# Two matmul stages of a chunked attention recurrence, recut into 64-row tiles that fill two PSUM banks in turn

**Profiler page.** How to read it: one execution, slowest core, us unless ns; L and a number is a source line. 1 busy time by engine, 2 the same in 40 slices (tenths; PEclk the granted TensorE clock), 3 DMA queues, 4 the chain that set the end, 5 groups by cost and what they waited for, 6 DMA issues and landing times.

```text
span 927.4 us, 26344 instructions
## 1 busy us (share of the span) xinstructions
PE 850.8 (92%) x11117; PEld 809.3 (87%) x11117; DVE 609.8 (66%) x1219; ACT 411.3 (44%) x784; POOL 172.0 (19%) x191
## 2 busy tenths in 40 slices
PE   1769989979989989999798999999999999999998
PEld 1659879878879879989697899999999999999998
DVE  8988877867877878533476647757477564775522
ACT  2566346346336346343364255623466234652311
POOL 2360570561371480331000000000000000000000
PEclk9879999998999998999899999999999999999999
DMA  9751664664575573247940010002000020000000
GB/s 313 229 183 48 239 205 139 212 204 141 168 260 170 191 229 88 65 129 237 365 190 0 2 52 22 1 1 74 1 22 1 1 73 1 22 2 1 22 22 22
DMA packets 58677, 100.79 MB, mean 109 GB/s; under 512 B 28529, under 2 KB 40562, under 8 KB 54898
## 3 DMA queue, kind: packets, MB, share of 16 engines
q1 hardware_dynamic: 58562, 99.11, 32.5%
HBM read 76.40 MB, written 22.70 MB: 107 GB/s over the span
## 4 chain that ended last, share of the span: by engine, by line
PE 41%; DVE 9%; ACT 1%; issue 1%; DVEq 0%; ACTq 0%
PE psum L1406 19%; PE psum L1466 10%; PE psum L1432 8%; PE psum L1486 2%; DVE stats L1275 1%; PE psum L1502 1%; DVE res L1285 1%; DVE hid L1221 1%; DVE cv L1298 1%; DVE res L1266 1%; DVE cv L1296 1%; DVE tok L1277 1%; DVE xn L1210 1%; DVE gs L1216 1%; DVE res L1267 1%
## 5 line engine op out<-in xcount | busy, mean ns | idle before, releaser
L1406 PE MATMUL psum<-xn,w 128*128 128x384 f32 x640 | 125.2, 339 | 0.2 <-DVE xn L1210 0.2
L1406 PEld LDWEIGHTS psum<-xn,w 128*128 128x128 f32 x640 | 110.5, 189 | 1.1 <-issue 0.6
L1406 PE MATMUL psum<-xs,w 128*128 128x384 f32 x512 | 96.8, 342 | 5.7 <-PEq L1617 3.6
L1406 PEld LDWEIGHTS psum<-xs,w 128*128 128x128 f32 x512 | 91.1, 193 | 6.2 <-issue 6.2
L1432 PE MATMUL psum<-w,gs 128*128 128x320 f32 x576 | 90.0, 311 | 5.4 <-DVE gs L1216 5.3
L1432 PEld LDWEIGHTS psum<-w,gs 128*128 128x128 f32 x576 | 86.2, 188 | 7.2 <-DVE gs L1216 7.2
L744 PE MATMUL bank<-at,kb 64*64 64x64 f32 x1536 | 57.5, 252 | 33.8 <-DMA xi<-in_xi 19.2
L744 PEld LDWEIGHTS bank<-at,kb 64*64 64x64 f32 x1536 | 52.2, 162 | 38.8 <-DMA xi<-in_xi 19.2
L555 DVE TENSOR_TENSOR inv<-inv,outer 128x31 f32<-128x31 f32 (+15 forms) x186 | 64.9, 349 | 6.4
L457 POOL TENSOR_TENSOR xi<-xi,w_end 40x320 f32<-40x320 f32 x44 | 30.9, 721 | 203.9 <-DVE xi L580 169.7
L1296 DVE SCALAR_TENSOR_TENSOR cv<-hp,conv,cv 128x768 f32<-128x768 f32 x32 | 32.5, 1017 | 53.1 <-ACT cv L1107 53.1
(11 more groups left out here) (131 smaller groups left out, 1661.2 us busy)
## 6 DMA issues: line engine op xcount, KB each, us to landing
kb<-in_kb SPq DMA_DIRECT2D x24, 512.0 KB, 8.0
rt<-in_rt SPq DMA_DIRECT2D x12, 1024.0 KB, 8.3
w_in<-in_tables SPq DMA_DIRECT2D x13, 499.0 KB, 3.8
high_scratch<-w_in SPq DMA_DIRECT2D x13, 499.0 KB, 4.2
low_scratch<-w_in SPq DMA_DIRECT2D x13, 499.0 KB, 3.8
at<-in_a SPq DMA_DIRECT2D x6, 1024.0 KB, 5.1
zt<-in_vt SPq DMA_DIRECT2D x12, 512.0 KB, 9.2
w_in<-in_w SPq DMA_DIRECT2D x18, 260.0 KB, 4.6
```

The lines of the kernel that those rows point to most:

```text
L1406: last = mm(ps[bank][:, 0:HALF], a[:, 128 * f:128 * f + 128], y[:, HALF * half:HALF * (half + 1)], start=(i == 0), stop=(i == len(every) - 1))
```

**Old kernel.**

| what | value |
|---|---|
| median of 3 runs | 925.3 us (922.54 to 932.03) |
| span of the profiled execution | 927.4 us |
| TensorE matmul busy | 850.8 us (92%) |
| TensorE weight load busy | 809.3 us (87%) |
| VectorE busy | 609.8 us (66%) |
| ScalarE busy | 411.3 us (44%) |
| GpSimd busy | 172.0 us (19%) |

**Computes.**

```python
for t in range(S):                      # B, H, S, D = 4, 8, 768, 40
    y[:, :, t] = np.einsum('bhd,bhde->bhe', rt, state)
    Sa = np.einsum('bhde,bhe->bhd', state, at)
    state_decay = state * wt[:, :, None, :] - np.einsum('bhd,bhe->bhde', Sa, bt)
    state = state_decay + np.einsum('bhd,bhe->bhde', vt, kt)
x = moe(y transposed to (B, S, H * D))  # relu(x @ w_in), conv of 3, gate, @ w_out
return moe2(x)                          # real part of fft2, layer norm, relu MLP
```

**Patch.**

`st` and `pu` are each recut. `pu` was one matmul per head, 128 rows by 128 columns of `inv_t`, which held the inverses of both chunks with zero blocks off the diagonal; it is now one matmul of 64 rows per head and chunk, with 80 stationary and 64 moving columns, the two chunks into two different banks. `st` was one matmul of 128x128 stationary by 128 moving columns per pair of heads; it is now four matmuls of 64x64 stationary by 64 moving columns, again into two banks. `inv_t` loses its zero blocks and halves. A job of either kind now claims two banks at once and is no longer issued in portions; the job lists are reordered to fit. `score` is written with a stride of two heads. The number of PSUM drains of both stages is the same.

```diff
@@ attention_jobs
+            elif stage == "pu" and stage in DOUBLE:
+                out += [(stage, step, c, n[2]) for c in range(2)]
+            elif stage in DOUBLE:
+                out += [(stage, step, n[1], 2 * n[2] + k) for k in range(2)]
...
+DOUBLE = ("pu", "st")
...
-    inv_t = sb("inv_t", [128, HEADS, 2, C])
+    inv_t = sb("inv_t", [128, HEADS, C])
...
@@ vector, st
-                nc.vector.tensor_tensor(score[:, b * NH:(b + 1) * NH, :], bank,
+                slots_b = slice(b // 2 * 2 * NH + b % 2, (b // 2 + 1) * 2 * NH, 2)
+                nc.vector.tensor_tensor(score[:, slots_b, :], bank,
...
@@ scalar, pu
-                four = slice(b * NH + 4 * c, b * NH + 4 * c + 4)
-                nc.scalar.copy(pu[:, four, :, :],
-                               t[0:2 * D, :].rearrange("p (h c t) -> p h c t", c=2, t=C)).then_inc(drained[bank], 1)
+                nc.scalar.copy(pu[:, heads, c, :],
+                               t[0:2 * D, :].rearrange("p (h t) -> p h t", t=C)).then_inc(drained[bank], 1)
...
@@ tensor
+            if stage in DOUBLE:
+                other = (stage, g, 1, b) if stage == "pu" else (stage, g, c, b + 1)
+                bank_2, n_2 = place[other]
+                two, lasts = (t, ps[bank_2]), [None, None]
+                if n_2 > 1:
+                    pe.wait_ge(drained[bank_2], n_2 - 1)
...
@@ tensor, pu
-                for i in range(lo, hi):
-                    h = b * NH + 4 * c + i
-                    last = mm(t[0:2 * D, 128 * i:128 * i + 128], rhs[:, h, :], inv_t[:, h, :, :],
-                              start=True, stop=True)
+                for i in range(8):
+                    h = b * NH + i
+                    for cc in range(2):
+                        r = slice(C * cc, C * cc + C)
+                        lasts[cc] = mm(two[cc][0:2 * D, C * i:C * i + C], rhs[r, h, :], inv_t[r, h, :],
+                                       start=True, stop=True)
...
@@ tensor, st
-                for i in range(lo, hi):
-                    n = 4 * b + i
-                    last = mm(t[:, 128 * i:128 * i + 128], zt[:, c, n, :], rt[:, c, n, :, :], start=True, stop=True)
+                for i in range(8):
+                    n = 4 * b + i
+                    for half in range(2):
+                        for k in range(2):
+                            r, out = slice(C * k, C * k + C), slice(C * half, C * half + C)
+                            lasts[k] = mm(two[k][out, C * i:C * i + C], zt[r, c, n, out], rt[r, c, n, k, :],
+                                          start=True, stop=True)
```

More of the change, by code:

```diff
@@ L52 @@
 decays:2:0:0 gram:2:1:3 sub:1 sub:1 sub:1 gram:2:1:0 unsplit:1:0:0 split:2:0:0 halve:1 eye:2:0:0 mj:1:0:1 gram:2:0:2
-mj:1:0:0 gram:2:0:1 diag:1:0:0 mt:1:0:0 gram:2:0:3 mt:1:0:1 gram:2:0:0 sub:2 sub:2 sub:2 sub:2 pu:1:0:2 pu:1:1:2 sub:2
-pu:1:1:0 sub:2 pu:1:0:3 pu:1:1:1 pu:1:0:0 sub:2 sub:2 sub:2 pu:1:0:1 pu:1:1:3 weights:3:0:0 sub:2 sub:2 sub:2 sub:2
-sub:2 sub:2 sub:2
+mj:1:0:0 gram:2:0:1 diag:1:0:0 mt:1:0:0 gram:2:0:3 mt:1:0:1 gram:2:0:0 sub:2 sub:2 sub:2 sub:2 pu:1:0:0 sub:2 pu:1:0:1
+sub:2 pu:1:0:2 sub:2 sub:2 sub:2 pu:1:0:3 weights:3:0:0 sub:2 sub:2 sub:2 sub:2 sub:2 sub:2 sub:2
@@ L56 @@
 """
 STEP = """
[L58 to L71, removed]
+sat:0:0:0 ta:1:0:0 sat:0:0:1 sa:0:0:1 ta:1:0:1 tb:1:1:3 sa:0:0:0 scan:2:0:0 ta:1:0:3 ta:1:0:2 st:0:0:0 akv:1:0:0:0
@@ new lines @@
+akv:1:0:0 sa:0:0:3 tb:1:1:2 akv:1:0:1:0 akv:1:0:1 scan:2:0:2 xn:0:0:0 st:0:0:1 akv:1:0:2:0 akv:1:0:2 akv:1:0:3:0
+scan:2:0:3 sub:1 scan:2:0:1 sa:0:0:2 tb:1:1:1 tb:1:1:0 fetch:0 akv:1:0:3 xn:0:0:2 xn:0:0:1 xn:0:0:3 y:0:0:0:0 y:0:0:0
+y:0:0:1:0 y:0:0:1 sub:1 tb:1:0:0 tb:1:0:1 y:0:0:2:0 y:0:0:2 xt:0:0:1 tb:1:0:3 sub:1 halve:0 sat:0:1:1 sub:1 sub:1 put:0
+at:2:0:0 sub:1 sub:1 keys:2:0:2 sat:0:1:0 sub:1 y:0:0:3:0 y:0:0:3 chunk:1:0:0 xt:0:0:0 sa:0:1:0 sa:0:1:1 sa:0:1:3
+keys:2:0:0 xn:0:1:0 st:0:1:0 sub:1 tb:1:0:2 sa:0:1:2 keys:2:0:1 sub:1 st:0:1:1 keys:2:0:3 sub:1 halve:1 fetch:1 xn:0:1:1
@@ new lines @@
+sub:1 xn:0:1:2 xn:0:1:3 y:0:1:0:0 put:1 y:0:1:1:0 ends:2:0:0 y:0:1:2:0 y:0:1:1 y:0:1:0 gram:2:1:0:0 sub:1 fetch:2 sub:1
+sub:1 gram:2:1:1:0 unsplit:1:0:0 y:0:1:2 eye:2:0:0 gram:2:0:0:0 y:0:1:3:0 gram:2:1:0 gram:2:1:1 gram:2:0:0 y:0:1:3
+diag:1:0:0 halve:2 gram:2:1:2:0 gram:2:1:3:0 gram:2:1:3 gram:2:1:2 gram:2:0:1:0 gram:2:0:1 mj:1:0:0:0 mj:1:0:1:0
+mj:1:0:1 mj:1:0:0 gram:2:0:3:0 gram:2:0:2:0 gram:2:0:2 gram:2:0:3 mt:1:0:0:0 mt:1:0:0 decays:2:0:3 decays:2:0:1 put:2
+xt:0:1:0 pu:1:0:0 mt:1:0:1:0 mt:1:0:1 pu:1:0:1 split:2:0:0 decays:2:0:0 sub:2 sub:2 decays:2:0:2 sub:2 pu:1:0:2 xt:0:1:1
@@ L72 @@
+sub:2 sub:2 sub:2 sub:2 sub:2 sub:2 pu:1:0:3 sub:2 sub:2 sub:2 weights:3:0:0 chunk:1:1:0 sub:2 sub:2 sub:2 sub:2
 """
@@ L74 @@
 fetch:0 sat:0:0:0 ta:1:0:0 sub:1 sub:1 sub:1 sub:1 sat:0:0:1 sa:0:0:1 ta:1:0:1 sub:1 sub:1 sub:1 tb:1:1:3 sa:0:0:0
[L75 to L82, removed]
+ta:1:0:3 ta:1:0:2 sub:1 sub:1 sub:1 st:0:0:0 akv:1:0:0:0 akv:1:0:0 sub:1 sa:0:0:3 tb:1:1:2 akv:1:0:1:0 akv:1:0:1
@@ new lines @@
+xn:0:0:0 st:0:0:1 sub:1 halve:0 put:0 fetch:1 akv:1:0:2:0 akv:1:0:2 sub:1 akv:1:0:3:0 sa:0:0:2 tb:1:1:1 tb:1:1:0
+akv:1:0:3 xn:0:0:2 xn:0:0:1 xn:0:0:3 y:0:0:0:0 y:0:0:0 sub:1 y:0:0:1:0 y:0:0:1 sub:1 tb:1:0:0 tb:1:0:1 y:0:0:2:0 y:0:0:2
+xt:0:0:1 halve:1 put:1 fetch:2 tb:1:0:3 sat:0:1:1 sat:0:1:0 y:0:0:3:0 y:0:0:3 chunk:1:0:0 unsplit:1:0:0 xt:0:0:0
+sa:0:1:0 sa:0:1:1 sa:0:1:3 mj:1:0:0 xn:0:1:0 st:0:1:0 mj:1:0:1 tb:1:0:2 sa:0:1:2 diag:1:0:0 mt:1:0:0 st:0:1:1 mt:1:0:1
+xn:0:1:1 xn:0:1:2 xn:0:1:3 y:0:1:0:0 y:0:1:1:0 y:0:1:2:0 y:0:1:1 y:0:1:0 halve:2 put:2 y:0:1:2 y:0:1:3:0 y:0:1:3
@@ L83 @@
+xt:0:1:0 pu:1:0:0 pu:1:0:1 pu:1:0:2 xt:0:1:1 pu:1:0:3 chunk:1:1:0
 """
 LAST = """
-sat:0:0:0 sat:0:0:1 sa:0:0:1 st:0:0:0 sa:0:0:0 xn:0:0:1 xn:0:0:0 sa:0:0:2 st:0:0:1 y:0:0:0 tables:0:0:0 sat:0:1:0
-sa:0:0:3 y:0:0:1 st:0:1:0 xt:0:0:0 xn:0:0:2 xn:0:0:3 y:0:1:0 st:0:0:3 st:0:0:2 y:0:0:3 y:0:0:2 rows:0:0:0 sat:0:1:1
-st:0:1:2 late:0:0:1 st:0:1:1 xt:0:0:1 st:0:1:3 y:0:1:1 y:0:1:2 y:0:1:3 rows:0:0:1
+sat:0:0:0 sat:0:0:1 sa:0:0:1 st:0:0:0 sa:0:0:0 xn:0:0:1 xn:0:0:0 sa:0:0:2 y:0:0:0 tables:0:0:0 sat:0:1:0 sa:0:0:3
@@ L88 @@
+y:0:0:1 st:0:1:0 xt:0:0:0 xn:0:0:2 xn:0:0:3 y:0:1:0 st:0:0:1 y:0:0:3 y:0:0:2 rows:0:0:0 sat:0:1:1 late:0:0:1 st:0:1:1
+xt:0:0:1 y:0:1:1 y:0:1:2 y:0:1:3 rows:0:0:1
 """
@@ L133 @@
 COUNTED = ("scan", "decays", "keys")
-UNITS = {"ta": 4, "tb": 4, "gram": 8, "akv": 8, "mj": 16, "mt": 16, "pu": 4, "sat": 8, "sa": 4, "st": 4, "xn": 8, "y": 4, "xt": 8}
+DOUBLE = ("pu", "st")
+UNITS = {"ta": 4, "tb": 4, "gram": 8, "akv": 8, "mj": 16, "mt": 16, "pu": 8, "sat": 8, "sa": 4, "st": 8, "xn": 8, "y": 4, "xt": 8}
 NOT_PSUM = ("part", "chunk", "weights", "fetch", "halve", "put", "tables", "rows", "late", "scan", "at", "decays", "keys", "ends", "eye", "split", "sub", "unsplit", "diag")
@@ L265, in attention @@
     inv_st = inv[:, :, :].rearrange("p t s -> p s t")
-    inv_t_pairs = inv_t[:, :, :, :].rearrange("p (n k) c t -> p n k c t", k=2)
+    inv_t_pairs = inv_t[:, :, :].rearrange("p (n k) t -> p n k t", k=2)
     def inv_d_slots(p, cc):
@@ L424, in _ @@
         nc.gpsimd.memset(flat[:, 0:Q * Q:Q + 1], 1.0).then_inc(s_ones, 1)
-        nc.gpsimd.memset(inv_t[:, :, :, :], 0.0).then_inc(s_zero, 1)
+        nc.gpsimd.memset(inv_t[:, :, :], 0.0).then_inc(s_zero, 1)
         nc.gpsimd.memset(x_t[:, :, :], 0.0).then_inc(s_zero, 1)
@@ L467, in _ @@
                     p = C * cc
-                    nc.gpsimd.tensor_copy(inv_t_pairs[p:p + Q, :, :, cc, 0:Q], inv_d_slots(p, cc)).then_inc(s_diag_low, 1)
+                    nc.gpsimd.tensor_copy(inv_t_pairs[p:p + Q, :, :, 0:Q], inv_d_slots(p, cc)).then_inc(s_diag_low, 1)
                     pool.wait_ge(s_diag_low, 2 * g + cc + 1)
@@ L629, in _ @@
                     p = C * cc + Q
-                    nc.scalar.copy(inv_t_pairs[p:p + Q, :, :, cc, Q:C], inv_d_slots(p, cc)).then_inc(s_diag_high, 1)
+                    nc.scalar.copy(inv_t_pairs[p:p + Q, :, :, Q:C], inv_d_slots(p, cc)).then_inc(s_diag_high, 1)
             if stage in NOT_PSUM or stage in ("st", "xn", "y") or (stage == "gram" and c == 0):
@@ L683, in _ @@
                     p = C * cc
-                    last = nc.scalar.copy(inv_t[p:p + Q, hs, cc, Q:C],
+                    last = nc.scalar.copy(inv_t[p:p + Q, hs, Q:C],
                                           t[p:p + Q, :].rearrange("p (h s) -> p h s", s=Q))
@@ L717, in _ @@
                 continue
+            if stage in DOUBLE and (c if stage == "pu" else b % 2):
+                continue
             bank, n = place[job]
@@ L781, in _ @@
                 pe.wait_ge(s_diag_high, 2 * (g + 1))
-                for i in range(lo, hi):
-                    h = b * NH + 4 * c + i
-                    last = mm(t[0:2 * D, 128 * i:128 * i + 128], rhs[:, h, :], inv_t[:, h, :, :],
-                              start=True, stop=True)
+                for i in range(8):
[4 more added lines that the diff above has]
```

(14 more changed lines are left out.)

**Effect.** The kernel now needs 3.2% more time.

The changed kernel takes 955.2 us (median of 4 runs, 953.6 to 959.1), the kernel before beside it 928.2 us (4 runs); the ratio is 1.0317, with a 95% interval from 1.0266 to 1.0368. The change makes the kernel 3.2% slower.

The account below looks back on a forecast made before the run. The prediction took TensorE to bound the recurrence: 19 us saved at `pu`, none at `st`, less 6 us for the first step and waits, so 925 less 13 gives 912 us, 898 to 929 in 8 of 10 cases.

Parts of the forecast that it names:

- TensorE sets the pace: In the recurrence TensorE is busy 46.9 and 45.2 of 50 us; time taken from it mostly shortens the kernel, until VectorE takes over.
- `pu` at 40 ns a record, 31 us: In `pu`, 384 records at 130 ns, 50.1 us, become 768 at an estimated 40 ns, 31 us, saving 19 us.
- `st` at 36 ns a record, no gain: In `st`, 384 records at 142 ns, 54.7 us, become 1536 at about 36 ns, 55 us, so nothing is saved.
- 6 us for waits: Taken off the saving: first step's `pu` not behind a full TensorE, and unsplittable jobs claiming two of six banks sometimes wait.
- The way to end slower: Row halves writing the same partitions don't overlap: `st` some 40 us dearer, `pu` gains nothing, about 955 us; slower by over 1%: 0.13.

Follow-up runs that it names:

- the tail: Changed kernel plus, after its last product on TensorE alone, 24 dense matmuls, 1024 64x64 quarter matmuls, 128 dense ones, result unused; the quarters took 58.5 us, 28.6 ns a record.

**Why the prediction was wrong.**

The prediction was 912 us (898 to 929) from 19 us of TensorE time saved at `pu`, none at `st`, less 6 us; measured were 955.2 us. The main cause of the loss is twofold, and each half was shown by putting back one product alone:

- **`st` in quarters outruns TensorE's instruction supply.** With `st` alone recut the kernel took 939.7 us against 923.9 us with neither recut: 15.8 us lost, though `st` fell from 49.0 to 33.1 us. The instructions come in packets of 256, at the quickest 3.3 us apart in any trace here, which feeds 128 records, 26 ns each; quarters use one in 16 ns. Idle gaps that end just behind such a packet were 13.4 us without and 38.9 us with quarters, and 14.6 us again with the same product cut into half as many matmuls. The same quarters on their own, at the end of the kernel, stop after almost every 128. The pace is not all of it: about half of this gap time in the changed kernel (18.9 of 39.2 us) lies behind packets that came 6 to 10 us after the one before. Those were late, and what made them late stays open.
- **`pu` in row halves leaves the clock low.** With `pu` alone recut the time at half clock rose from 71.7 to 129.7 us. The kernel took 936.4 us in the median, but its runs spread from 922 to 944 us and the quicker half is level with the kernel before, so what this recut costs alone is not settled. With `st` in quarters beside it, it cost 15.6 us (939.7 to 955.2 us). The clock falls among short waits ahead of `pu`. Where the old 128-row product saw it come back, a stretch of 64 records of the new one ran at 71 ns each to its end. Ten dense matmuls ahead of it brought it to 42 ns and the whole changed kernel from a ratio of 1.0317 to 1.0185.

Point by point:

1. *TensorE sets the pace, so time taken from it mostly shortens the kernel.* This is the step that failed. It read a busy share of 90 to 94% as matmuls to be made cheaper, and priced each at the pace of a full clock with the program always at hand. Both conditions changed with the recut: idle time rose by 26 us and the clock over the recurrence fell from 0.96 to 0.86. An estimate from the traces, TensorE's busy time weighed with the clock granted in it, from 60 us to the first feed-forward product, parts the outcome. The work in full-clock time fell from 345 to 304 us, by 41 us, about twice the 19 us forecast. What the low clock added to it rose from 14 to 57 us, by 43, and the idle time from 30.5 to 56.9 us. Together these are the 28.5 us by which the recurrence got longer.
2. *`pu` at 40 ns a record, 31 us.* Right at full clock (42 ns, 32.5 us with dense work ahead), wrong as it ran: 60 ns, 46.3 us, since its small tiles ran for a large part at half clock.
3. *`st` at 36 ns a record, no gain.* The rate was taken from the quarters of the key products, 37 ns, with the reason that weight loads set it. Those use two of the four quarters in turn; all four with two banks reach 16 ns alone and 22 ns in the kernel. `st` fell from 54.7 to 33.5 us. By itself this miss would have made the forecast too high; the same quick pace is what drove the supply dry. The Trainium skill ("TensorEngine Tiling (Array Packing)", Key Properties) states that different tiles can load and multiply in parallel; the 16 ns agree.
4. *6 us for waits, from jobs that claim two banks and cannot be split.* The claim costs nothing that could be seen: half as many matmuls with the same claim had 1.7 us of waits ahead of `st`, and the new order alone measured 0.9958. The waits that did come were four times as large and of another kind.
5. *The way to end slower: row halves that write the same output partitions do not overlap, `st` over 60 ns a record and 40 us dearer, `pu` gains nothing, 955 us.* The time is the measured one by luck, the mechanism is not: `st` took 22 ns a record and fell by 21 us, and `pu` gained little (4 us) because of the clock. An agreeing total proves nothing of its terms.

What the trace before already held: idle "issue" waits inside jobs (19.0 us of gaps that end behind an instruction packet), and the timeline of `pu` at 0.55 while the clock was about to come back. Neither entered the forecast.

The Trainium skill ("Runtime: NRT & Kernel Launch", Instruction fetch mechanics) states that engines refill their instruction store in 16 KiB blocks of 256 instructions and that the cost is mostly hidden, as instructions are dispatched slower than the store is filled. The size agrees with these runs. The rest does not hold for TensorE here: it took 256 instructions in 2.09 us, 8 ns each, and waited 1.1 to 1.9 us for the next packet.

**What to carry to other kernels.**

Count the instructions per microsecond that a recut product will need, and hold them against the quickest spacing of instruction packets in the trace; here that was 128 small float32 matmul records with their loads per 3.3 us or more, so tiles quicker than 26 ns a record gain only in bursts. Look at the granted clock in the stretch where the change acts, not only over the kernel: a product that happens to run while the clock comes back may be worth more dense than cheap. A wait named "issue" in the middle of a job with no semaphore in it is a question to the instruction queue first.

**What the runs showed of the hardware.**

- Four 64x64 quarters in turn, over two banks, run at 16 ns a float32 matmul record (2.09 us for 128), less than half the 37 ns of the kernel's two-quarter products. Row halves with 128 stationary and 64 moving columns take 67 ns (51.7 us for 768).
- TensorE's instruction packets were never under 3.3 us apart in the recurrences of these kernels; in the tail, where nothing else moved, they were 3.4 to 4.0 us apart as long as quarters ran.
- Gaps of 1.1 to 1.9 us from the supply, in a stretch otherwise full of quarters, went with a granted clock of 0.91. Which of the gaps brings the clock down was not taken apart further.
- What is still open: what held up the packets behind the longest gaps of the recurrence, and why one recut leaves the runs of a kernel so far apart (922 to 944 us with `pu` alone recut, 934 to 955 us with `st` in row halves). The clock went with the time, but what decides in a given run whether it falls was not tried.
